# Second half of a weight load held back until a tile's rows have landed, and one PSUM copy moved from VectorE to ScalarE

## What was changed

ScalarE copies the first tile's layer-2 result out of `bank[4]` after it has made tile 1's high parts; VectorE no longer does, and with it goes its wait on `s_ys` at that step. GpSimd waits on `s_xs[1]` between its requests for the first and the second half of run 2's weights.

```diff
@@ scalar, moe_step
                     act.activation(high_rows[:, 4 * h:4 * h + 4, :], bank[2 + h][:, :].rearrange("p (k t) -> p k t", k=4),
                                    ACT.Copy).then_inc(sem["hh"], 1)
+                if isinstance(t, int) and t == 1:
+                    act.wait_ge(sem["l2"], 1)
+                    act.activation(y_sb[0][:, :], bank[4][:, :], ACT.Copy).then_inc(sem["y"], 1)
                 if s is not None:
@@ gpsimd
             load_w(1, 0)
+            pool.wait_ge(s_xs[1], 16)
             load_w(1, 1)
@@ vector, moe_step
-                dve.wait_ge(s_ys[s], lap * 16 + 16)
-                y_copy(t - 1, y_sb[s])
+                if not isinstance(t, int) or t > 1:
+                    dve.wait_ge(s_ys[s], lap * 16 + 16)
+                    y_copy(t - 1, y_sb[s])
                 h_low(t)
```

## What the kernel has to compute

```python
def reference(q, k, v, moe, moe2):
    x = attention(q, k, v)                       # (1536, 512)
    logits = x @ w_gate + modality_bias[modality_id]
    e_idx = np.argmax(logits, axis=1)            # one of 8 experts
    gate_w = softmax(logits)[arange(N), e_idx]
    for e in range(8):                           # w1[e] 512x1024, w2[e] 1024x512
        mask = e_idx == e
        h = np.maximum(x[mask] @ w1[e], 0.0)
        out[mask] = gate_w[mask, None] * (h @ w2[e])
    h = np.maximum(out @ w_in, 0.0)              # 512x2048
    return h * h @ w_out                         # 2048x512
```

## Baseline

| | us |
|---|---|
| time, median of 3 runs (lowest, highest) | 528.13 (526.54, 529.02) |
| span of the profiled execution | 524.7 |
| TensorE matmuls busy | 510.8 (97%) |
| VectorE busy | 226.0 (43%) |
| ScalarE busy | 187.3 (36%) |
| GpSimd busy | 87.1 (17%) |
| DMA, mean over the span | 105 GB/s |

### Profiler output for the unedited kernel

The page is one execution under the profiler, slowest core; times in us unless marked ns, Lnnn a source line. Parts: engine busy times, 40 slices in busy tenths (PEclk is TensorE's granted clock), DMA queues, the critical chain, the costliest instruction groups (busy, mean ns, idle before and its releaser), DMA issues.

```text
span 524.7 us, 9417 instructions
## 1 busy us (share of the span) xinstructions
PE 510.8 (97%) x3116; PEld 411.4 (78%) x3117; DVE 226.0 (43%) x441; ACT 187.3 (36%) x354; POOL 87.1 (17%) x110
## 2 busy tenths in 40 slices
PE   8899999989999999999999999999999999999995
PEld 4578788768888888888788888888888888888884
DVE  3787687965322636227552322432232243223221
ACT  1867675124423545325431221332121233122121
POOL 4434344107610041300000000300000020000002
PEclk9999999989999999999999999999999999999999
DMA  8999765374481546530300000300000020000002
GB/s 285 318 282 351 236 223 222 128 294 60 112 292 40 188 173 239 200 98 23 102 0 2 0 1 0 140 20 0 0 0 0 0 80 0 0 0 0 0 0 80
DMA packets 19018, 54.92 MB, mean 105 GB/s; under 512 B 2848, under 2 KB 3120, under 8 KB 18480
## 3 DMA queue, kind: packets, MB, share of 16 engines
q1 hardware_dynamic: 11200, 27.47, 17.1%
q0 software_dynamic: 5200, 23.62, 12.3%
q10 hardware_dynamic: 2592, 3.49, 1.8%
HBM read 42.51 MB, written 12.07 MB: 104 GB/s over the span
## 4 chain that ended last, share of the span: by engine, by line
PE 91%; DVE 5%; DMA 1%; issue 1%; ACT 1%; POOL 0%; POOLq 0%; SPq 0%; ACTq 0%
PE psum L1647 9%; PE psum L1648 9%; PE psum L1646 9%; PE psum L1662 8%; PE psum L1663 8%; PE psum L1664 8%; PE psum L1553 4%; PE psum L1554 4%; PE psum L1555 4%; PE psum L1530 4%; PE psum L1532 4%; PE psum L1531 4%; PE psum L1390 2%; PE psum L1563 2%; PE psum L1365 2%; PE psum L1405 2%
## 5 line engine op out<-in xcount | busy, mean ns | idle before, releaser
L1320 DVE TENSOR_TENSOR sq<-r_sb 128x512 f32<-128x512 f32 x48 | 33.2, 692 | 141.3 <-ACT r_sb L730 137.4
L730 ACT ACTIVATE r_sb<-psum 128x512 f32<-128x512 f32 x48 | 28.7, 597 | 143.7 <-PE psum L1648 143.7
L1662 PE MATMUL psum<-W,s_hi 128*128 128x512 f32 x192 | 75.9, 395 | 0.0
L1647 PE MATMUL psum<-z_lo,W 128*128 128x512 f32 x192 | 75.8, 395 | 0.0
L1648 PE MATMUL psum<-z_hi,W 128*128 128x512 f32 x192 | 75.8, 395 | 0.0
L1646 PE MATMUL psum<-z_hi,W 128*128 128x512 f32 x192 | 75.8, 395 | 0.0
L1663 PE MATMUL psum<-W,s_hi 128*128 128x512 f32 x192 | 75.5, 393 | 0.0
L1664 PE MATMUL psum<-W,s_lo 128*128 128x512 f32 x192 | 75.4, 392 | 0.0
L888 POOL DMA_INDIRECT out<-o_sb,sorted_m x12 | 11.6, 970 | 293.2 <-DVE o_sb L1336 290.9
L1322 DVE TENSOR_TENSOR s_lo<-sq,s_hi 128x512 fp32r<-128x512 f32 x48 | 33.2, 693 | 33.5 <-ACT s_hi L732 33.5
L732 ACT ACTIVATE s_hi<-sq 128x512 fp32r<-128x512 f32 x48 | 30.3, 632 | 41.7 <-DVE sq L1320 41.7
(11 more groups left out here) (204 smaller groups left out, 733.0 us busy)
## 6 DMA issues: line engine op xcount, KB each, us to landing
raw<-in_w POOLq DMA_DIRECT2D x4, 2048.0 KB, 10.8
raw<-in_w_io POOLq DMA_DIRECT2D x4, 2048.0 KB, 7.9
v_in<-in_v SPq DMA_DIRECT2D x12, 390.0 KB, 11.9
raw<-in_w SPq DMA_DIRECT2D x8, 512.0 KB, 4.3
kT<-in_kT SPq DMA_DIRECT2D x8, 400.0 KB, 8.1
q_in<-in_q SPq DMA_DIRECT2D x12, 256.0 KB, 9.3
X<-in_vT SPq DMA_DIRECT2D x4, 768.0 KB, 12.7
x_in<-xs_d SPq DMA_DIRECT2D x12, 256.0 KB, 2.8
```

The source lines that it names most:

```text
L1320: dve.tensor_tensor(sq[:, :], r_sb[:, :], r_sb[:, :], ALU.mult).then_inc(sem["sqs"], 1)
L1647: pe.matmul(bank[f % 2][:, :], wh, z_lo[:, k, :], start=False, stop=False)
L1662: pe.matmul(bank[2 + j][:, :], s_hi[f % SBUFS][:, tok], wh, start=(f == 0), stop=False)
```

## Expected

The prediction took TensorE to bound the kernel (91% of the chain that ended last). Gains of 0.45, 2.45 and 1.9 us sum to 4.8 at most; 528.1 less 4.6 gives 523.5 us, range 521.8 to 526.2.

## On the chip

The kernel now needs 0.8% less time.

The changed kernel takes 521.87 us (median of 9 runs, 520.83 to 525.47), the kernel before 528.03 us in the runs beside it (523.54 to 530.19). The ratio is 0.992, 95% interval 0.9895 to 0.9946: faster by 2.9 to 5.5 us. The profiled execution has a span of 521.5 us, against 524.7. Ratios and intervals compare fast runs alone; of all kernels here only the one with the held-back load alone had slow ones, two of twelve (528.52 and 528.92 us), which its median includes and its ratio does not.

What follows compares the result with a forecast made beforehand.

Steps and rivals of the forecast that it cites:

- the two places where TensorE stood still: TensorE's gaps before tile 1's layer 2 (0.45 us) and before the transpose of tile 3's rows (2.45 us); both should go.
- The wait for the rows, 2.45 us: TensorE's gap before the transpose of tile 3's rows, claimed to go once only 2 MB of weights are ahead.
- The step behind it: Tile 3's rows, behind only 2 MB, should land near 107.5, before TensorE wants them at about 108.5.
- The fall of the clock, 1.9 us: Behind the wait for tile 3's rows the clock falls to 0.66 and 0.50; some 1.9 us should go with that wait.
- The wait of 0.45 us for the low part of the hidden rows (h_lo): TensorE's gap before tile 1's layer 2, behind VectorE's copy; moving the copy to ScalarE should save 0.45 us.
- The late second half: The second half of run 2's weights should land near 116 instead of 115, with nothing waiting for it.
- the 18 us between 116 and 133.91: Second half of run 2's weights: landing near 116, first split by ScalarE at 133.91, so nothing waits.
- The way to the other side: Late half delays GpSimd's scatters some 5 us and its split; TensorE waits at tile 4's layer 2: 530 us; slower, chance 0.05.
- The sum: Both TensorE gaps and the clock's fall together: 4.8 us at most, 4.6 taken off the kernel's time.

## Review

### Why the prediction was right, and where its terms were off

The main cause of the gain is that the second 2 MB of run 2's weights no longer stand ahead of the fourth tile's rows (tile 3 in the code). TensorE no longer waits 2.45 us for these rows, and its clock no longer falls behind that wait. The stretch in question runs from the transposes of tile 1's hidden rows to the transpose of tile 4's rows, 23.73 us before the change. With GpSimd's wait alone the kernel took 522.76 us against 526.52 for the kernel before beside it, ratio 0.9909 (0.9878 to 0.9939), and this stretch was 4.19 us shorter; with both parts of the change it was 4.62 us shorter.

- **What bounds the kernel there.** The prediction took the two places where TensorE stood still as the only ones that count, with a fall of its clock behind the second. That held: both are gone from the changed kernel's waits, the clock stays at 1.00 in all slices from 98 to 120 us, and from tile 4's transpose to the end both kernels take 403 us.
- **The wait for the rows, 2.45 us.** It went, as forecast; from layer 2 of tile 1 to the rows' transpose is 4.38 us instead of 6.85. The step behind it was off: the rows were to land 3.3 us after they were asked for and a microsecond before TensorE wants them. They took 4.2 us and landed just as it came to them. The margin was in fact nil. With both halves of the weights held back, so that none was ahead of them, they took 2.6 us.
- **The fall of the clock, 1.9 us.** The mechanism is right. In the kernel before, TensorE ran at full clock (1.00 in the slices up to 112 us), stood still for 2.45 us until 111.57, and then showed 0.66 and 0.50, half rate or 1.2 GHz. With ten unused matmuls put into the gap, so that 0.48 us of it was left, and nothing else changed, it kept 1.00, 2.4 GHz, and the kernel took 523.96 us, ratio 0.9951 (0.9921 to 0.998). The size was 1.6 us, not 1.9 (9.89 us against 8.26 from tile 3's to tile 4's transpose). The largest part of the error is in eight transposes of hidden rows that ran at half rate. The prediction took the difference of the two durations, 1.91 less 1.03 or 0.88, but the end of a row overlaps the start of the next. From start to start they took 1.56 and 0.79, a difference of 0.77. The Trainium skill, "TensorE: Matmul & The Clock Gate", section "HAM oscillation — how this bites in real kernels", describes such a fall: a wait for a DMA puts the clock back to half and the next work starts cold. The traces agree in that 0.50 stands behind the wait and 1.00 where the wait is gone. They differ in that the first microsecond of work still ran at 1.00 in the kernel before, and that the idle gaps the section warns of are longer than the 2.45 us that were enough here; the measurement decides.
- **The wait of 0.45 us for the low part of the hidden rows (h_lo), by moving the copy of the first tile's result from VectorE to ScalarE.** The prediction counted it as a gain of its own. It is one only because the rows come in time: with the copy moved and the load not held back, TensorE waited 3.13 us for the rows instead of 2.45, and the stretch was 0.99 us longer than in the kernel before. The time was 527.57 us, ratio 1.0019 (0.9993 to 1.0046). On top of the held-back load the copy is worth 0.43 us (the stretch took 19.54 us with the held-back load alone and 19.11 with both, 23.73 before).
- **The late second half.** It was to land near 116, a microsecond later than before. GpSimd could only ask at 111.36, 1.3 us after the rows landed, and the half took 12.1 us from there. It was in by about 123, against about 116 in the kernel before (asked for at 100.54, landed 15.1 us later). That cost nothing, as ScalarE came to it at 128.57, but the slack was 5 us, not the 18 us between 116 and 133.91 that the prediction argued with. The way to the other side, that GpSimd's own split would come too late, did not come true: TensorE has no such wait, and GpSimd's twelve small scatters began at 115.38, not later than the 116.75 of the kernel before.
- **The sum.** Forecast 4.8 us at most, 4.6 used; the traces show 0.52 for h_lo, 2.47 for the rows and 1.63 for the clock, 4.62 in all. The clock gave 0.27 us less than forecast and the other two 0.09 more, so that 4.6 matches the traces' 4.62 is the luck of taking 4.6 for 4.8. The time of 521.87 us is below the 523.5 us forecast and within its range. The gap between the two medians, 6.2 us, is more than the trace's 4.62; runs of one kernel scatter by 4 to 9 us here, and the ratio's interval, 2.9 to 5.5 us, holds the trace's figure.

### What to carry to other kernels

A small load that the bounding engine waits for should not be asked for behind large ones that nobody needs yet: here 4 MB ahead of 256 KB made 2.6 us into 7.3. Price such a wait with the clock behind it; of 4.1 us that the late rows cost, 1.6 were the clock. Take the cost of a slower clock from starts of rows, not from their durations. Order changes by what comes next on the path: taking 0.5 us off ahead of a load that lands late gives nothing, and made the idle time longer; and a load held back too far, as with both halves here, comes back as a wait on another path (0.63 us of TensorE's time, behind ScalarE's and VectorE's split).

### What the runs showed that was not expected

- A longer gap cost more than its length. With the copy moved and the load not held back, TensorE waited 3.13 us instead of 2.45, and the work behind it took 10.91 us instead of 9.89. The clock was at half rate before the gap was over, from about 108.8 to 115.6 us, with the gap ending at 109.96; in the kernel before it fell near 112.6, a microsecond after the gap, and was back at 116. So 5.6 us of work ran at half rate instead of 3.4. That is one trace of each, and whether the gap's length or its place in time sets when the clock falls was not tried. The mean granted clocks of all runs point the same way: their median is 0.991 in the 12 runs of that kernel and 0.994 in 34 of the kernel before.
- Much of the scatter between runs of one kernel goes with the clock. In the 34 runs of the kernel before, the 13 at a mean granted clock of 0.994 took 525.9 us on average and the 7 at 0.991 took 528.4. With the held-back load alone the median clock is 0.997, with both parts 0.997, with the gap filled 0.998. So one trace can understate or overstate what the clock cost the kernel before.
- Ten added matmuls with unused results made the kernel faster by 1.1 to 4.2 us. They did it by keeping TensorE busy where it had stood still: the rows came no earlier, and the granted clock stayed at 1.00.
- The rows, asked for by SyncE 3.7 us after the second half of the weights, landed at 111.5, 4 us ahead of it (100.54 and 15.1 make 115.6). So they did not wait for all that was asked for before them. The Trainium skill, "DMA: Bandwidth & Descriptors", section "Queues, rings and completion order", says that each DMA engine takes turns between the queues that have work for it. The trace agrees in that the later and smaller load ended first, yet the turns did not shield it: 7.3 us instead of 2.6.
- The first half of the weights took 8.5 us from its request before and 8.7 after; the held-back second half took 12.1 us in the changed kernel, where GpSimd's small scatters began at 115.38, while it was still under way. Whether they slowed it was not tried.
